# Mixing the second layer's weights during the first layer's attention

### What does this kernel compute?

```python
scores = scale * np.matmul(q, k.transpose(0, 1, 3, 2))          # q, k, v: (4, 8, 576, 64)
scores = np.where(mask, scores, -1000000000.0)                  # 0 <= row - column < 64
attn = softmax(scores)
x = (attn @ v).transpose(0, 2, 1, 3).reshape(2304, 512)

h = x @ w_in                                                    # (2304, 512) @ (512, 2048)
x = np.maximum(0.01 * h, h) @ w_out                             # (2304, 2048) @ (2048, 512)

h = x @ w_in2
out = (h * np.cos(h)) @ w_out2
```

### What does the change do?

The mixing of layer 2's weights leaves GpSimd. VectorE now makes the sums and the lo parts and ScalarE the hi parts, one product at a time at fixed steps, in the attention of chunks 2 to 4 (that is, while TensorE works on chunks 1 to 3 of layer 1). One group is spread over three pairs of the attention. Each product goes through one of three staging buffers of 128x512 to the scratch in HBM. All 24 groups of layer 2 then load their mixed weights from the scratch. The ring of layer 1's hidden tiles shrinks from four to three buffers to make room for two of the staging buffers. The raw weights of the second product of layer 2 have the four load slots for themselves.

```diff
-GR = 4
+GR = 3
+MIX_PAIRS = 3
+MIX_SUMS = 6
+MIX_HI = {8: (P1, P6), 14: (P2,), 19: (P7,), 24: (P5,), 26: (P4,), 31: (P3,)}
+MIX_LO = {10: (P1, P6), 16: (P2,), 21: (P7,), 26: (P5,), 28: (P4,), 33: (P3,)}
+STAGES = 3

+def mix_slot(c, p, r):
+
+    w = PAIRS * (c - 2) + p
+    return (w // MIX_PAIRS, STEP * (w % MIX_PAIRS) + r) if c >= 2 else (0, -1)

 sync:
+            def load_pair(i):
+                if i == 0:
+                    sp.wait_ge(w_ready, 2 * FT)
+                else:
+                    sp.wait_ge(mixed_done, PRODUCTS * i)
+                for k in range(2):
+                    slot = WSTAGES - WSTAGES2 + k
+                    sp.dma_start(w_raw[:, slot, :], w_in[FT + 2 * i + k]).then_inc(w_raw_in[slot], 16)
-            def store_mixed(i):
-                sp.wait_ge(mixed_done, PRODUCTS * (i + 1))
-                sp.dma_start(mixed_dram[i], mixed[i % 2][:].bitcast(F32)).then_inc(mixed_stored[i % 2], 16)
+            def store_mixed(i, e):
+                u = PRODUCTS * i + e
+                k = u % STAGES
+                sp.wait_ge(mixed_done, u + 1)
+                sp.dma_start(mixed_dram[i, :, e], stage[k][:].bitcast(F32)).then_inc(mixed_stored[k], 16)
             def load_mixed(q):
-                sp.wait_ge(product_done, PRODUCTS * (q - 1))
-                sp.wait_ge(mixed_stored[q % 2], 16 * (FP // 2))
+                if q == 0:
+                    sp.wait_ge(up_done, FT * (N1 - 1) + 4)
+                    for k in range(STAGES):
+                        sp.wait_ge(mixed_stored[k], 16 * -(-(PRODUCTS * FP - k) // STAGES))
+                elif q == 1:
+                    sp.wait_ge(up_done, FT * N1)
+                else:
+                    sp.wait_ge(product_done, PRODUCTS * (q - 1))
                 sp.dma_start(mixed[q % 2][:].bitcast(F32), mixed_dram[q % FP]).then_inc(mixed_in[q % 2], 16)

 gpsimd:
-                if j == 2:
-                    sum_w(0)
-                    split_mixed(0)
...
-            for q in range(FP - 1):
-                sum_w(q + 1)
-                split_mixed(q + 1)

 tensor, product(q, e):
-                if c == 0:
-                    pe.wait_ge(mixed_done, PRODUCTS * i + e + 1)
-                elif e == 0:
-                    pe.wait_ge(mixed_in[q % 2], 16 * ((q - FP) // 2 + 1))
+                if e == P1:
+                    pe.wait_ge(mixed_in[q % 2], 16 * (q // 2 + 1))

 scalar, attention(c, k):
+                i, slot = mix_slot(c, p, r)
+                if p < PAIRS:
+                    for e in MIX_HI.get(slot, ()):
+                        mixed_hi(i, e)
 scalar, window(q):
-                if q == 0:
-                    for e in range(P6):
-                        mixed_hi(1, e)
...
-                if q == 0:
-                    for e in range(P6, PRODUCTS):
-                        mixed_hi(1, e)
...
-                if c == 0 and 1 <= i < FP - 1:
-                    for e in range(PRODUCTS):
-                        mixed_hi(i + 1, e)

 vector, attention(c, k):
+                i, slot = mix_slot(c, p, r)
+                if p < PAIRS:
+                    if slot == MIX_SUMS:
+                        sum_w(i)
+                    for e in MIX_LO.get(slot, ()):
+                        mixed_lo(i, e)
+            def sum_w(i):
+
+                for k in range(2):
+                    dve.wait_ge(w_raw_in[WSTAGES - WSTAGES2 + k], 16 * (2 * FT // WSTAGES + i + 1))
+                if i > 0:
+                    dve.wait_ge(mixed_done, PRODUCTS * i)
+                dve.tensor_tensor(s1, a21, a22, ALU.add).then_inc(w2_sums_done, 1)
+                dve.wait_ge(w2_sums_done, 3 * i + 1)
+                dve.tensor_tensor(a21, a11, a21, ALU.subtract).then_inc(w2_sums_done, 1)
+                dve.tensor_tensor(s2, s1, a11, ALU.subtract).then_inc(w2_sums_done, 1)
+            def mixed_lo(i, e):
+                u = PRODUCTS * i + e
+                w = stage[u % STAGES]
+                dve.wait_ge(mixed_hi_done, u + 1)
+                dve.tensor_tensor(w[:, 1], w_products[e], w[:, 0].bitcast(F32), ALU.subtract).then_inc(mixed_done, 1)
+                if e == P2:
+                    dve.wait_ge(mixed_done, u + 1)
+                    dve.tensor_tensor(a12, a12, s2, ALU.subtract).then_inc(w2_last_sum_done, 1)
```

More of the change, by code:

```diff
@@ L68 @@
          + [(t, 1) for t in range(FT - LEAD, FT)])
-UNITS2 = ([("down", 0), ("down", 1), ("up", 0), ("up", 1)] + [("down", t) for t in range(2, 13)]
-          + [("up", 2), ("up", 3), ("down", 13), ("down", 14), ("up", 4), ("up", 5), ("down", 15)]
-          + [("up", t) for t in range(6, FT)])
+MIX_PAIRS = 3
[3 more added lines that the diff above has]
+STAGES = 3
 ON_DVE = 4
@@ L83 @@
 AT_G = AT_X + 8 * KT * WIDE
-AT_QK = AT_G + 8 * GR * WIDE
+AT_STAGE = AT_G + 8 * GR * WIDE
+AT_QK = AT_STAGE + 16 * KH * P
 AT_V = AT_QK + 4 * QRING * (QC + KC)
@@ L98, with g_slot @@
 XC_BYTES = 8 * PRODUCTS * KH * HALF
+def mix_slot(c, p, r):
+    w = PAIRS * (c - 2) + p
+    return (w // MIX_PAIRS, STEP * (w % MIX_PAIRS) + r) if c >= 2 else (0, -1)
+def g_slot(n, j):
+    return (FT * n + j + 2) % GR
 def pair(c, p):
@@ L166, in build @@
         xc = at("xc", AT_UP + MIXED_BYTES, [P, PRODUCTS, 2, KH, HALF], F32R)
-        g2 = [at("g2_0", AT_G, [P, 2, BIG], F32R), at("g2_1", AT_G + 8 * BIG, [P, 2, BIG], F32R),
-              at("g2_2", AT_UP + MIXED_BYTES + XC_BYTES, [P, 2, BIG], F32R)]
+        g2 = [at("g2_0", AT_UP + MIXED_BYTES + XC_BYTES, [P, 2, BIG], F32R),
+              at("g2_1", AT_G + 8 * BIG, [P, 2, BIG], F32R), at("g2_2", AT_G, [P, 2, BIG], F32R)]
         x2 = at("x2", AT_QK, [P, KT, BIG])
@@ L173, in build @@
         turns = at("turns", AT_QK + 8 * KT * BIG + 12 * KH * HALF, [P, BIG])
-        ws = at("ws", AT_QK + 8 * KT * BIG + 12 * KH * HALF + 4 * BIG, [P, 2, KH, P])
+        stage_places = (AT_STAGE, AT_STAGE + 8 * KH * P, AT_WRAW + 12 * DM)
+        stage = [at(f"stage{k}", place, [P, 2, KH, P], F32R) for k, place in enumerate(stage_places)]
         angles = [at("angles0", AT_ACT, [P, BIG]), at("angles1", AT_GRAW, [P, BIG])]
@@ L222, in build @@
         y_stored = sem("y_stored")
-        w2_freed = sem("w2_freed")
         w2_sums_done = sem("w2_sums_done")
@@ L228, in build @@
         mixed_done = sem("mixed_done")
-        mixed_stored = [sem(f"mixed_stored{i}") for i in range(2)]
+        mixed_stored = [sem(f"mixed_stored{i}") for i in range(STAGES)]
         mixed_in = [sem(f"mixed_in{i}") for i in range(2)]
@@ L276, in tile_number, with down_slot, down_loads @@
             return 2 * q + (1 - f)
[L278 to L282, removed]
+        def down_slot(t):
+            return WSTAGES - WSTAGES2 + t % WSTAGES2
+        def down_loads(t):
+            return 16 * (2 * FT // WSTAGES + (FP if t % WSTAGES2 < 2 else 0) + t // WSTAGES2 + 1)
+        raw_pair = [w_raw[:, WSTAGES - WSTAGES2 + k, :].rearrange("p (h k f) -> p h k f", h=2, k=KH) for k in range(3)]
+        a11, a12 = raw_pair[0][:, 0], raw_pair[0][:, 1]
+        a21, a22 = raw_pair[1][:, 0], raw_pair[1][:, 1]
+        s1, s2 = raw_pair[2][:, 0], raw_pair[2][:, 1]
+        w_products = [a11, s2, a12, a21, s1, a22, a12]
         block = ctx.enter_context(nc.Block())
@@ L310, in load_weights, with load_down @@
                 sp.dma_start(w_raw[:, u % WSTAGES, :], src[t]).then_inc(w_raw_in[u % WSTAGES], 16)
-            def load_unit(u):
-                if u < WSTAGES2:
-                    sp.wait_ge(w_ready, 2 * FT - WSTAGES2 + u + 1)
-                else:
[L316 to L320, removed]
+            def load_pair(i):
+                if i == 0:
+                    sp.wait_ge(w_ready, 2 * FT)
+                else:
+                    sp.wait_ge(mixed_done, PRODUCTS * i)
+                for k in range(2):
+                    slot = WSTAGES - WSTAGES2 + k
+                    sp.dma_start(w_raw[:, slot, :], w_in[FT + 2 * i + k]).then_inc(w_raw_in[slot], 16)
+            def load_down(t):
+                if t < WSTAGES2:
+                    sp.wait_ge(mixed_stored[(PRODUCTS * FP - 1) % STAGES], 16 * ((PRODUCTS * FP - 1) // STAGES + 1))
+                    sp.wait_ge(mixed_stored[STAGES - 1], 16 * (PRODUCTS * FP // STAGES))
+                else:
+                    sp.wait_ge(down2_w_done, t - WSTAGES2 + 1)
+                sp.dma_start(w_raw[:, down_slot(t), :], w_out[FT + t]).then_inc(w_raw_in[down_slot(t)], 16)
             def load_x2(c):
@@ L329, in load_x2, with store_pair @@
                 sp.dma_start(x2[:], hidden_dram[:, :, BIG * c:BIG * c + BIG]).then_inc(x2_in, 16)
-            def store_mixed(i):
-                sp.wait_ge(mixed_done, PRODUCTS * (i + 1))
-                sp.dma_start(mixed_dram[i], mixed[i % 2][:].bitcast(F32)).then_inc(mixed_stored[i % 2], 16)
-            def load_mixed(q):
-                sp.wait_ge(product_done, PRODUCTS * (q - 1))
-                sp.wait_ge(mixed_stored[q % 2], 16 * (FP // 2))
+            def store_mixed(i, e):
[3 more added lines that the diff above has]
```

(100 more changed lines are left out.)

### What did one profiled run look like?

One profiled execution on the slowest core, in us unless ns is written; L12 is line 12 of the kernel. 1 busy time (PEld: TensorE's weight loads), 2 busy tenths in 40 slices (PEclk: granted clock), 3 DMA queues, 4 the chain that ended last, 5 costly groups with the idle time before them and its releaser, 6 DMA issues. The chain is left out here.

```text
span 860.4 us, 13236 instructions
## 1 busy us (share of the span) xinstructions
PE 842.4 (98%) x5020; PEld 717.4 (83%) x5020; DVE 407.1 (47%) x618; ACT 409.3 (48%) x864; POOL 316.4 (37%) x513
## 2 busy tenths in 40 slices
PE   8899999999999999999999999999999999999998
PEld 5889877887778777788887788988898888899886
DVE  5575444334443444422111547566565555654554
ACT  5676433334333333323534566576553554644533
POOL 5574245304452055405846477846030005000000
PEclk9999999999999999999999999999999999999999
DMA  9763112202112111023213375353462332622401
GB/s 301 238 195 111 39 53 72 72 19 83 53 53 77 63 53 39 2 74 121 70 46 131 129 293 178 121 194 138 168 235 86 117 141 86 223 107 86 172 1 73
DMA packets 32318, 97.12 MB, mean 113 GB/s; under 512 B 2944, under 2 KB 5888, under 8 KB 29184
## 3 DMA queue, kind: packets, MB, share of 16 engines
q1 hardware_dynamic: 32256, 96.28, 32.1%
HBM read 72.16 MB, written 24.12 MB: 112 GB/s over the span
## 5 line engine op out<-in xcount | busy, mean ns | idle before, releaser
L648 PE MATMUL y_ps<-g_both,w_down 128*128 128x512 f32 (+1 forms) x960 | 213.1, 370 | 0.2 <-DVE g_both L1143 0.2
L697 PE MATMUL h_ps<-xc,mixed 128*128 128x384 f32 x1008 | 204.5, 338 | 6.3 <-ACT h L930 3.1
L697 PEld LDWEIGHTS h_ps<-xc,mixed 128*128 128x128 f32 x1008 | 180.5, 188 | 23.7 <-issue 7.2
L648 PEld LDWEIGHTS y_ps<-g_both,w_down 128*128 128x128 f32 x960 | 167.3, 188 | 32.2 <-issue 2.8
L631 PE MATMUL h_ps<-x_hi,w_up 128*128 128x512 f32 (+1 forms) x640 | 186.2, 375 | 0.0
L440 POOL COPY probsT<-probs 32x128 f32<-32x128 f32 x336 | 110.1, 328 | 174.8 <-DVE probs L1078 93.2
L718 PE MATMUL y_ps<-w_down,g 128*128 128x512 f32 x576 | 155.9, 394 | 0.2 <-DVE g L1212 0.2
L1143 DVE TENSOR_TENSOR g_both<-g_raw,g_both 128x512 fp32r<-128x512 f32 (+1 forms) x80 | 57.5, 718 | 168.5 <-ACT g_both L853 168.4
L631 PEld LDWEIGHTS h_ps<-x_hi,w_up 128*128 128x128 f32 x640 | 115.1, 190 | 22.1 <-issue 2.8
L631 PE MATMUL h_ps<-x_lo,w_up 128*128 128x512 f32 (+1 forms) x320 | 118.4, 370 | 0.0
L844 ACT ACTIVATE g_raw<-h_ps 128x512 f32<-128x512 f32 (+1 forms) x80 | 43.9, 548 | 156.0 <-PE h_ps L631 155.6
(11 more groups left out here) (92 smaller groups left out, 780.4 us busy)
## 6 DMA issues: line engine op xcount, KB each, us to landing
mixed<-mixed_w SPq DMA_DIRECT2D x16, 1792.0 KB, 7.4
mixed_w<-mixed SPq DMA_DIRECT2D x8, 1792.0 KB, 6.7
qk_sb<-qk SPq DMA_DIRECT2D x36, 288.0 KB, 3.7
v_sb<-values SPq DMA_DIRECT2D x36, 256.0 KB, 2.7
w_raw<-w_in SPq DMA_DIRECT2D x32, 256.0 KB, 5.3
w_raw<-w_out SPq DMA_DIRECT2D x32, 256.0 KB, 3.4
x<-layer_out SPq DMA_DIRECT2D x3, 1536.0 KB, 11.7
layer_out<-y_out SPq DMA_DIRECT2D x4, 1024.0 KB, 5.2
```

What stands on the lines that cost most here:

```text
L648: mm = pe.matmul(y_ps[m // 2][:, m % 2, 0:width], w_down[:, j, w, cols], g_both[:, r, g, 0:width], start=j == 0 and a == 0, stop=j == FT - ...
L697: mm = pe.matmul(h_ps[:, e % 2, 0:HALF], mixed[q % 2][:, e, w, kt], xc[:, e, x, kt], start=e in OPENS and kt == 0 and a == 0, stop=kt == K ...
```

### What were the times without the change?

| quantity | before |
|---|---|
| time, median of 3 | 862.33 us (861.4 to 862.7) |
| profiled execution, its own time | 862.47 us |
| span of the profiled execution | 860.4 us |
| TensorE (PE) busy | 842.4 us, 98% |
| VectorE (DVE) busy | 407.1 us, 47% |
| ScalarE (ACT) busy | 409.3 us, 48% |
| GpSimd (POOL) busy | 316.4 us, 37% |
| mean granted TensorE clock | 0.998 of full speed |

### What did the forecast say?

TensorE was taken to set the pace, idle only in four waits at the seam between the layers. 862.3 - 4.7 = 857.6 us, plus a few tenths for new small waits, gave 857.9 us, range 856.6 to 861.2.

### Faster or slower?

Faster: a run takes 0.65% less time than it did.

The kernel after the change takes 857.2 us (median of 4 runs, 855.63 to 858.58), beside 862.52 us before on the same chip (also 4 runs, 861.4 to 862.95). The ratio is 0.9935, with a 95% interval of 0.9923 to 0.9947. That is 5.3 us less, inside the predicted range; the prediction said 857.9 us.

What follows compares the result with a forecast made beforehand.

Steps and rivals of the forecast that it cites:

- The first of the four waits: TensorE's 1.77 us wait at the seam between the layers, for the copy of h11 behind group 1's mixed copies; should go.
- The second wait: TensorE's 1.41 us wait at the seam, for group 0's angle, sine and copy; expected to stay, mixing not in it.
- The third and the fourth: TensorE's seam waits of 1.74 and 1.15 us, for results behind mixed copies of groups 2 and 3; should go.
- The sum of 4.66 us: Predicted gain at the seam from the first, third and fourth waits going: 1.77 + 1.74 + 1.15 us.
- a few tenths taken off for new waits: Allowance of a few tenths of a us for new small waits, taking the forecast from 857.6 to 857.9 us.
- The added work: Mixing in the attention, thought off the path: at most 37 us more on VectorE, 23 us on ScalarE.
- VectorE may come over 2 us late: Room claimed per pair of attention tiles before TensorE waits: 8.1 us, of which GpSimd's block moves take 5.2.
- The slower way that was named: Late raw weights delay VectorE and the block moves; TensorE waits about 1 us in each of eight groups: 866 us; slower 0.08.
- The operations' cost: VectorE's 88 added operations of 128x256, estimated from a copy of that size at 417 ns: at most 37 us.
- The hidden tiles: Layer 1's hidden tiles, claimed to have as much room as VectorE (over 2 us) with three buffers.
- the early loads of mixed weights: The three early loads of mixed weights, each claimed to have a window of slack.

### Why was the prediction right?

**The main cause.** At the start of layer 2 the kernel before mixed the weights of the next groups on GpSimd and ScalarE. ScalarE stood in order for GpSimd's sums, and behind these waits stood the copies and the chain of angle and sine whose results TensorE needs. Three of TensorE's waits came at the end of such chains, 1.77, 1.74 and 1.15 us. With the mixing done earlier, in the attention, they are gone, and layer 2 takes 5.50 us less from its first matmul to its last wait (382.89 to 377.39 us), beside 5.3 us in the medians.

How much of this is the link between the two engines was tested in the kernel after the change. ScalarE's 49 copies put back with no link took 857.05 us, GpSimd's 77 operations put back with no link 857.62 us, and both put back with links like the old ones between them 858.52 us. These medians lie close and their ranges overlap, but the traces are plain. With no link TensorE's waits at the seam are those of after the change, and with it 2.10 of the 5.50 us came back in layer 2. So the load of either engine alone costs nothing, as far as it was put back, and the link brings waits.

The other 3.4 us are not reproduced by a run. They are a first wait that is shorter by 1.33 us, a third that is shorter by 0.65 us, and the fourth, which did not come back, with about 1.4 us. The traces explain the first: GpSimd's operations were lighter (0.59 us for 0.70 to 0.74), so ScalarE was 1.33 us earlier. The fourth had more causes than the link. Its chain began with raw weights for which GpSimd stood 5.23 us, and towards its end four operations of VectorE took 5.99 us in place of 3.87, with GpSimd busy beside them. Those 2.1 us are more than the wait of 1.15 us. That it needed the late load, the link and the load on VectorE together is read from one trace, and no run separates them.

**The first of the four waits goes, since the copy of h11 no longer stands behind the mixed copies.** Right. Counted from the first matmul of layer 2, the copy now starts after 4.06 us, and it started after 6.94 us before. Putting only that copy first in the kernel before did not make the gain: 861.97 us, no change clear of the noise, and 0.67 us less in layer 2. The wait went, but the next one grew from 1.41 to 2.40 us, because a VectorE operation of 0.96 us took 1.96 us beside one of GpSimd. The gain comes whole only when the mixing leaves the seam.

**The second wait, of the chain of angle and sine of group 0, stays.** Right: 1.32 us after, 1.41 us before, with 0.17 and 0.21 us behind it.

**The third and the fourth, for results behind the mixed copies of groups 2 and 3, go.** Right: from 490 to 560 us TensorE is busy without a gap. The reason given was only ScalarE's and VectorE's place behind the mixed copies. That VectorE's own operations were also slower beside GpSimd, as on the way to the fourth wait, was not foreseen.

**The sum of 4.66 us, with a few tenths taken off for new waits.** Too small by 0.6 to 0.8 us. The waits that the profile lists in layer 2 shrank by 6.28 - 1.49 = 4.79 us, but layer 2 from its first matmul to its last wait by 5.50 us. The other 0.71 us is about 0.24 us for each of three waits. A likely reason, which no run tests, is that the profile counts a wait from the modelled end of the last matmul, while TensorE also loses the overlap of matmuls on both sides of it. The new small waits did not come: in the attention TensorE is busy 86.00 of 86.00 us, as before. Both errors point the same way, and the forecast of 857.9 us is 0.7 us too high for it.

**The added work lies off the path.** Right, and the reason given, room for VectorE, held with a wrong number. With the mixing of seven of the eight groups left out of the attention the kernel took 857.23 us, so the added work costs nothing. The estimate was that VectorE may come over 2 us late, out of a pair of 12 steps of 0.67 us, 8.1 us. No row shown gives the 0.67 us. A pair lasts 9.6 us (217.06 to 226.68), of which the attention's own matmuls take 1.2. Moreover the moves start when TensorE releases them, 2.25 us or more after VectorE's transposes. With VectorE made 4.7 us late in every group the kernel took 857.76 us, and TensorE waited only twice, 0.8 us in all. The slower way that was named, 1 us for each late load of raw weights, needs loads later than that. The operations' cost was slightly undersized, 437 ns for at most 417.

**The hidden tiles have as much room with three buffers, and the early loads of mixed weights have slack.** Right as far as TensorE shows it: it is busy in all of the 258 us from 128 to 386 us, and no wait of TensorE for a load of mixed weights appears after the change.

### What carries over to other kernels?

Where an engine that feeds the bottleneck waits in order for a slow helper, look at what stands behind that wait. Its own work can be free (49 copies cost nothing) while the link costs microseconds. Moving one instruction ahead of it can take a wait away and give it back in the next one, so test on the whole seam. Moving the linked work to a stretch in which every engine has room removed three of four waits here. Measure that room in the timeline, from the producer's end to the start of the next step and from that step's end to the consumer's need, and not from the nominal length of a step.

### What did the runs show of the hardware?

VectorE and GpSimd can hold each other up. A VectorE operation with two SBUF inputs of 128x768, 0.96 us when nothing was beside it, took 1.96 us when it began 0.15 us after the start of a GpSimd operation of 1.29 us (with the copy of h11 alone put first in the kernel before). It ended 0.82 us after GpSimd's (477.69 and 476.87 us). In the kernel before itself, the two angle operations on the way to the fourth wait, of 1.46 and 1.62 us, also ended 0.82 us after the GpSimd operation that had begun before them (514.38 and 513.56, 516.91 and 516.09 us). The Trainium skill's page "SBUF — State Buffer", section "SBUF: two separate sides", says that such a VectorE operation and a GpSimd operation that reads SBUF take the same pair of ports as an exclusive lock, and that the later one blocks until the other is over. The traces agree with that rule in these three cases. GpSimd's block moves of 32x128 took 327 ns on the mean with the mixing of seven groups left out of the attention and 351 ns with it, which fits the same rule the other way round, though that change also took away copies of ScalarE and transfers.

A wait costs TensorE more than its length, about 0.24 us here beside the idle time that the profile lists. With the work of both engines put back and linked, two waits of 0.44 and 1.09 us came back, and layer 2 took 2.10 us more, again more than their 1.53 us.

With the copy of h11 alone put first in the kernel before, TensorE's granted clock after an idle time of 2.40 us was 0.65 and 0.78 in two stretches of 3 us, 480 to 486 us, and one group of six matmuls took 2.26 us for 1.28. After the idle time of 1.74 us in the kernel before, the stretch of 498 to 504 us kept a clock of 1.00. This is one trace of each.
